# A fused attention and mixing kernel: loads, engine order and filler matmuls of the first batch changed

## The edit

- The four loads of k of pair 0, and those of pair 1, are shared between the two queues: SyncE's loads head 0 of both pairs, ScalarE's head 1. Before, SyncE's queue loaded pair 0 and ScalarE's pair 1. The early loads of q and v of pairs 2 and 3 swap places.
- `qsume`, the sum of q's exponentials with the constant 1e-09, was a scalar_tensor_tensor of `qsum` with itself (the larger of sum + 1e-09 and sum). Now `qsum` has a second column that holds 1e-09, set once, and a tensor_reduce adds the two columns. It runs in all batches.
- `warm` is new: small matmuls of the identity with itself on TensorE, 34 in all, written into a bank of PSUM that is free then. They stand before `kv` of pair 0 (16 of them) and at seven other places of the first batch's order.
- ScalarE, GpSimd, VectorE and TensorE have a new order of the first batch's steps; the high and low part of w_in's second half are each made and announced in two parts, and the low parts now come after the last `q_mul`.

```diff
         ksum, _ = place("ksum", [P, PAIRS])
         kinv, _ = place("kinv", [P, PAIRS])
         qmax, _ = place("qmax", [P, PAIRS, TT * 2])
-        qsum, _ = place("qsum", [P, PAIRS, TT * 2])
-        qsume, _ = place("qsume", [P, PAIRS, TT * 2])
+        qsum, _ = place("qsum", [P, 2, TT * 2, 2])
+        qsume, _ = place("qsume", [P, 2, TT * 2])
         qinv, _ = place("qinv", [P, PAIRS, TT * 2])
         stats, _ = place("stats", [P, TT, 6])
         muvar, _ = place("muvar", [P, TT, 2])
...
             return t.rearrange("p j (h d) -> p h j d", h=2)
 
 
+        def load_half(queue, d, src, landed, b, p, h):
+
+            queue.dma_start(d[:, h, 0:4], src[b, 2 * p + h, 0:SM, :].rearrange("(p j) d -> p j d", j=4)
+                            ).then_inc(landed, 16)
+            queue.dma_start(d[h * SR:(h + 1) * SR, :, 4, :], src[b, 2 * p:2 * p + 2, SM:S, :].rearrange("h p d -> p h d")
+                            ).then_inc(landed, 16)
+
         def load_full(queue, d, src, landed, b, p):
 
             for h in range(2):
...
                     nc.sync.dma_start(scratch[B, m * P:(m + 1) * P, bass.ts(b, SR)], us[:, m, SM:S]
                                       ).then_inc(st_u[m], 16)
 
-            load_k(nc.sync, 0, 0)
+            for p in range(2):
+                load_half(nc.sync, by_head(kfull(0, p)), k, ld_k[p], 0, p, 0)
             load_v(nc.sync, 0, 0)
             load_v(nc.sync, 0, 1)
             load_k(nc.sync, 0, 2)
             load_k(nc.sync, 0, 3)
+            load_q(nc.sync, 0, 2)
             load_v(nc.sync, 0, 2)
-            load_q(nc.sync, 0, 2)
+            load_q(nc.sync, 0, 3)
             load_v(nc.sync, 0, 3)
-            load_q(nc.sync, 0, 3)
             win_d = w_in.rearrange("(k p) n -> p k n", p=P)
             nc.sync.dma_start(win_full[:, :, G:2 * G], win_d[:, :, G:2 * G]).then_inc(ld_w["win_v"], 16)
             nc.sync.dma_start(b_raw[:, :], b_sg.rearrange("(a s) -> a s", a=1).to_broadcast([P, S])
...
                 last.then_inc(pe_wsg, 1)
 
 
+            def warm(bank, n, free=None):
+
+                if free is not None:
+                    pe.wait_ge(*free)
+                for _ in range(n):
+                    mm(psum[:, bank, 0:P], ident[:, :], ident[:, :], start=True, stop=True)
+
             pe.wait_ge(s_const, 4)
             pe.wait_ge(s_ones, 4)
             kmax_T(0, 0)
             kmax_B(0, 0)
+            warm(0, 16)
             kv(0, 0, first=True)
+            warm(0, 2)
             kmax_T(0, 1)
+            warm(0, 2)
             qT(0, 0)
             kmax_B(0, 1)
+            warm(4, 2)
+            kv(0, 1)
             qT(0, 1)
-            kv(0, 1)
+            warm(4, 2)
             x(0, 0)
             kv(0, 2)
             qT(0, 2, (qTl_ready.sem, qTl_ready.done(0, 1)))
             x(0, 1)
             kv(0, 3)
+            warm(5, 4, (xl_ready.sem, xl_ready.done(0, 0)))
             qT(0, 3, (xl_ready.sem, xl_ready.done(0, 0)))
+            warm(1, 3, (xl_ready.sem, xl_ready.done(0, 1)))
             x(0, 2, (xl_ready.sem, xl_ready.done(0, 1)))
+            warm(3, 3, (qTl_ready.sem, qTl_ready.done(0, 2)))
             x(0, 3)
-            pe.wait_ge(s_lo["win_v"], 1)
+            pe.wait_ge(s_lo["win_v"], 2)
             v_half(0, 0)
             turn_wsg(0)
             v_half(0, 1)
...
                 copy(halves(tmp_u[:, m % 2]), feat(W_SLOT[m])).then_inc(wc_ready.sem, 1)
 
 
-            load_k(nc.scalar, 0, 1)
+            for p in range(2):
+                load_half(nc.scalar, by_head(kfull(0, p)), k, ld_k[p], 0, p, 1)
             load_q(nc.scalar, 0, 0)
             load_q(nc.scalar, 0, 1)
             act.wait_ge(s_const, 4)
...
                 copy(wsg_hi[:, js, 0:SM], feat_bank(WSG_SLOT[js], 0))
                 copy(wsg_hi[:, js, SM:S], feat_bank(WSG_SLOT[js], 1)[:, 0:SR]).then_inc(hi_wsg, 1)
 
+            def win_v_h(part):
+                rows = slice(2 * part, 2 * part + 2)
+                act.wait_ge(ld_w["win_v"], 16)
+                copy(win_hi[:, rows, G:2 * G], win_full[:, rows, G:2 * G]).then_inc(s_hi["win_v"], 1)
+
             v_hi_(0, 0)
+            k_exp(0, 0)
+            v_hi_(0, 1)
+            q_exp(0, 0)
             v_4(0, 0)
-            v_hi_(0, 1)
-            k_exp(0, 0)
-            q_exp(0, 0)
             k_exp(0, 1)
+            q_exp(0, 1)
+            kv_h(0, 0)
             v_4(0, 1)
-            q_exp(0, 1)
+            qT_h(0, 0)
             v_hi_(0, 2)
-            qT_h(0, 0)
-            kv_h(0, 0)
-            v_4(0, 2)
-            v_hi_(0, 3)
-            qT_h(0, 1)
             k_exp(0, 2)
             q_exp(0, 2)
+            v_4(0, 2)
+            kv_h(0, 1)
+            qT_h(0, 1)
+            x_h(0, 0)
+            v_hi_(0, 3)
             k_exp(0, 3)
-            kv_h(0, 1)
-            x_h(0, 0)
-            act.wait_ge(ld_w["win_v"], 16)
-            copy(win_hi[:, :, G:2 * G], win_full[:, :, G:2 * G]).then_inc(s_hi["win_v"], 1)
             q_exp(0, 3)
             qT_h(0, 2)
             v_4(0, 3)
+            win_v_h(0)
             x_h(0, 1)
             kv_h(0, 2)
+            win_v_h(1)
             kv_h(0, 3)
             qT_h(0, 3)
             x_h(0, 2)
...
                 copy(wout_hi[:, :, :], wout_full[:, :, :]).then_inc(s_hi["wout"], 1)
 
             def small_weights():
-                act.wait_ge(s_zero, 1)
+                act.wait_ge(s_zero, 2)
                 act.wait_ge(ld_w["u"], 32)
                 for c in (0, 2, 3):
                     last = copy(u4[:, :, c * RANK:(c + 1) * RANK], u_raw[:, :])
...
                 pool.wait_ge(hi_wsg, js + 1)
                 sub(wsg_lo[:, js], wsg_full[:, js], wsg_hi[:, js]).then_inc(lo_wsg, 1)
 
+            q_sub(0, 0)
             v_lo_(0, 0)
-            q_sub(0, 0)
-            v_lo_(0, 1)
             k_lo_(0, 0)
             q_sub(0, 1)
             k_lo_(0, 1)
             q_mul(0, 0)
-            v_lo_(0, 2)
+            v_lo_(0, 1)
             q_mul(0, 1)
             q_sub(0, 2)
+            v_lo_(0, 2)
             k_lo_(0, 2)
             q_sub(0, 3)
+            q_mul(0, 2)
             v_lo_(0, 3)
-            q_mul(0, 2)
             k_lo_(0, 3)
-            pool.wait_ge(s_hi["win_v"], 1)
-            sub(win_lo[:, 0:2, G:2 * G], win_full[:, 0:2, G:2 * G], win_hi[:, 0:2, G:2 * G])
             q_mul(0, 3)
-            sub(win_lo[:, 2:KT, G:2 * G], win_full[:, 2:KT, G:2 * G], win_hi[:, 2:KT, G:2 * G]
-                ).then_inc(s_lo["win_v"], 1)
+            for part in range(2):
+                rows = slice(2 * part, 2 * part + 2)
+                pool.wait_ge(s_hi["win_v"], part + 1)
+                sub(win_lo[:, rows, G:2 * G], win_full[:, rows, G:2 * G], win_hi[:, rows, G:2 * G]
+                    ).then_inc(s_lo["win_v"], 1)
             pool.wait_ge(s_hi["win_u"], 1)
             sub(win_lo[:, :, 0:G], win_full[:, :, 0:G], win_hi[:, :, 0:G]).then_inc(s_lo["win_u"], 1)
             for j in range(TT):
...
 
             def q_sum(b, p):
                 dve.wait_ge(qexp_ready.sem, qexp_ready.done(b, p))
-                ve.tensor_reduce(qsum[:, p], per_head(qfull(b, p)), AX.X, ALU.add).then_inc(qsum_ready.sem, 1)
+                ve.tensor_reduce(qsum[:, p % 2, :, 0], per_head(qfull(b, p)), AX.X, ALU.add).then_inc(qsum_ready.sem, 1)
                 dve.wait_ge(qsum_ready.sem, qsum_ready.done(b, p))
-                ve.scalar_tensor_tensor(out=qsume[:, p], in0=qsum[:, p], scalar=EPS_SM, in1=qsum[:, p], op0=ALU.add,
-                                        op1=ALU.max).then_inc(qsume_ready.sem, 1)
+                ve.tensor_reduce(qsume[:, p % 2], qsum[:, p % 2], AX.X, ALU.add).then_inc(qsume_ready.sem, 1)
                 dve.wait_ge(qsume_ready.sem, qsume_ready.done(b, p))
-                ve.reciprocal(qinv[:, p], qsume[:, p]).then_inc(qinv_ready.sem, 1)
+                ve.reciprocal(qinv[:, p], qsume[:, p % 2]).then_inc(qinv_ready.sem, 1)
 
             def sub(o, a, hi):
                 return ve.tensor_tensor(o, a, hi.bitcast(F32), ALU.subtract)
...
                 sub(t1s[rows, :], psum[rows, T1_BANK, :], t1s[rows, :]).then_inc(t1l_ready.sem, 1)
 
 
+            ve.memset(qsum[:, :, :, 1], EPS_SM).then_inc(s_zero, 1)
             ve.memset(u_raw[0:SR, 4, :], 0.0).then_inc(s_zero, 1)
-            dve.wait_ge(s_zero, 1)
+            dve.wait_ge(s_zero, 2)
             for t in (v_both, v_both0):
                 ve.memset(t[:, :, 1, :, P:P + 2].bitcast(F32), 0.0)
                 ve.memset(t[:, :, 0, 0:4, P:P + 2].bitcast(F32), 1.0)
...
             k_max(0, 2)
             q_sum(0, 0)
             k_max(0, 3)
+            kv_inv(0, 0)
             q_sum(0, 1)
             k_colmax(0, 1)
-            kv_inv(0, 0)
-            k_sub(0, 2)
             kv_l(0, 0)
             q_max(0, 2)
+            k_sub(0, 2)
             k_sub(0, 3)
             qT_l(0, 0)
             kv_inv(0, 1)
...
             qT_l(0, 1)
             kv_l(0, 1)
             x_l(0, 0)
```

(4 more changed lines are left out.)

## The computation

```python
def _attn_ref(q, k, v):                      # (8, 8, 576, 64) each
    q_s = np.exp(q - np.max(q, axis=-1, keepdims=True))
    q_s = q_s / (np.sum(q_s, axis=-1, keepdims=True) + 1e-09)
    k_s = np.exp(k - np.max(k, axis=2, keepdims=True))
    k_s = k_s / (np.sum(k_s, axis=2, keepdims=True) + 1e-09)
    kv = np.einsum('bhsd,bhse->bhde', k_s, v)
    return np.einsum('bhsd,bhde->bhse', q_s, kv)

def _moe_ref(x, w_in, g_ln, w_sg, b_sg, w_out):
    u, v = split(gelu(x @ w_in))
    v_n = layernorm(v) * g_ln
    v_s = np.einsum('ts,bsd->btd', w_sg, v_n) + b_sg[None, :, None]
    return x + (u * v_s) @ w_out

def _moe2_ref(x, U, V, w_ch1, w_ch2):
    u = x + (x.transpose(0, 2, 1) @ U @ V).transpose(0, 2, 1)
    return u + np.maximum(u @ w_ch1, 0.0) @ w_ch2
```

## The kernel as it stood

| what | value |
|---|---|
| median of 3 runs | 1419.31 us (1417.71 to 1420.46) |
| time of the profiled execution | 1417.81 us |
| its span in the profile | 1416.0 us |
| TensorE busy | 1375.5 us, 97% of the span |
| VectorE, ScalarE, GpSimd busy | 941.8, 676.9, 695.1 us |
| TensorE busy from 0 to 10 us of the span | 0.50 us |
| from 10 to 20 us | 4.24 us |
| from 20 to 30 us | 8.65 us |
| from 30 to 40 us | 7.45 us |

### One profiled run, no edit

One profiled execution on the slowest core, in us unless ns is written; L12 is line 12 of the kernel. 1 busy time (PEld: TensorE's weight loads), 2 busy tenths in 40 slices (PEclk: granted clock), 3 DMA queues, 4 the chain that ended last, 5 costly groups with the idle time before them and its releaser, 6 DMA issues.

```text
span 1416.0 us, 20571 instructions
## 1 busy us (share of the span) xinstructions
PE 1375.5 (97%) x7545; PEld 1205.9 (85%) x7545; DVE 941.8 (67%) x1497; ACT 676.9 (48%) x1124; POOL 695.1 (49%) x504
## 2 busy tenths in 40 slices
PE   5999999999999999999999999999999999999997
PEld 4898989999999989897888888888888888888886
DVE  7777979797878788763345656755675555755554
ACT  5656565655655556543344334443354333543332
POOL 6584646364554727332573445634465355733320
PEclk9999999999999999999999999999999999999999
DMA  8523131313132232033333212241211510112111
GB/s 191 127 47 99 38 95 35 87 44 84 53 75 70 61 83 56 34 90 108 120 89 124 85 31 60 60 149 60 60 52 38 179 59 31 60 55 94 60 45 59
DMA packets 202558, 107.87 MB, mean 76 GB/s; under 512 B 138560, under 2 KB 179648, under 8 KB 201472
## 3 DMA queue, kind: packets, MB, share of 16 engines
q1 hardware_dynamic: 198464, 106.06, 26.4%
q10 hardware_dynamic: 4032, 0.98, 0.4%
HBM read 88.12 MB, written 18.87 MB: 76 GB/s over the span
## 4 chain that ended last, share of the span: by engine, by line
PE 85%; DVE 6%; POOL 3%; SPq 3%; DMA 1%; ACT 1%; issue 1%; DVEq 0%
PE psum L749 17%; PE psum L995 9%; PE psum L997 9%; PE psum L996 9%; PE psum L929 7%; PE psum L932 7%; PE psum L931 7%; PE psum L737 3%; PE psum L739 3%; PE psum L738 3%; SPq L481 1%; DVE y_lo L1895 1%; SPq L487 1%; PE psum L724 1%; DMA q_full<-in_q 1%; PE psum L789 1%
## 5 line engine op out<-in xcount | busy, mean ns | idle before, releaser
L1620 POOL TENSOR_TENSOR w_lo<-w_full,w_hi 128x768 fp32r<-128x768 f32 (+1 forms) x72 | 177.3, 2465 | 160.6 <-ACT w_hi L1178 159.9
L2110 DVE TENSOR_TENSOR r_buf<-psum,r_buf 128x512 f32<-128x512 f32 x260 | 178.7, 689 | 79.9 <-PE psum L997 72.8
L995 PE MATMUL psum<-hid_hi,w_hi 128*128 128x512 f32 x576 | 225.6, 392 | 0.2 <-DVE hid_lo L2082 0.2
L997 PE MATMUL psum<-hid_hi,w_lo 128*128 128x512 f32 x576 | 224.5, 390 | 0.0
L996 PE MATMUL psum<-hid_lo,w_hi 128*128 128x512 f32 x576 | 224.3, 389 | 0.0
L1178 ACT ACTIVATE hid_full<-psum 128x512 f32<-128x512 f32 x128 | 76.6, 598 | 232.1 <-PE psum L932 232.1
L929 PE MATMUL psum<-ub_hi,w_hi 128*128 128x512 f32 x448 | 176.3, 394 | 0.0
L932 PE MATMUL psum<-ub_hi,w_lo 128*128 128x512 f32 x448 | 174.6, 390 | 0.0
L931 PE MATMUL psum<-ub_lo,w_hi 128*128 128x512 f32 x448 | 174.5, 389 | 0.0
L1405 ACT ACTIVATE hid_hi<-hid_full 128x512 fp32r<-128x512 f32 x128 | 79.6, 630 | 145.4 <-DVE hid_full L2100 118.2
L2082 DVE SCALAR_TENSOR_TENSOR hid_lo<-hid_full,hid_hi 128x512 fp32r<-128x512 f32 x128 | 91.9, 718 | 58.3 <-ACT hid_hi L1405 58.2
(11 more groups left out here) (174 smaller groups left out, 3371.2 us busy)
## 6 DMA issues: line engine op xcount, KB each, us to landing
w_full<-in_moe_w_ch SPq DMA_DIRECT2D x40, 512.0 KB, 3.6
w_full<-in_moe_w_ch SPq DMA_DIRECT2D x40, 256.0 KB, 2.7
v_full<-in_v SPq DMA_DIRECT2D x64, 128.0 KB, 2.7
u_scratch<-us SPq DMA_DIRECT2D x32, 256.0 KB, 2.0
r_buf<-u_scratch SPq DMA_DIRECT2D x16, 512.0 KB, 9.0
out_dram<-obuf SPq DMA_DIRECT2D x8, 1024.0 KB, 7.7
k_full<-in_k SPq DMA_DIRECT2D x62, 128.0 KB, 2.7
q_full<-in_q SPq DMA_DIRECT2D x60, 128.0 KB, 2.6
```

The source lines that it names most:

```text
L995: mm(o, w2_hi[:, s, r, wc], hid_hi[:, s, r, ch], start=(fresh and r == 0), stop=False)
L997: last = mm(o, w2_lo[:, s, r, wc], hid_hi[:, s, r, ch], start=False, stop=(full and r == 1))
L1620: return nc.gpsimd.tensor_tensor(o, a, hi.bitcast(F32), ALU.subtract)
L2110: ve.tensor_tensor(r[:, n, ch, :], psum[:, n, :], r[:, n, ch, :], ALU.add).then_inc(e_ready.sem, 1)
```

## Timing with the edit

Run time stayed within half a per cent, down by 0.35%.

| kernel | median | runs | ratio to before, 95% interval |
|---|---|---|---|
| before | 1419.51 us | 6 (1417.71 to 1420.46) | 1 |
| changed | 1413.88 us | 6 (1412.74 to 1416.46) | 0.9965 [0.9955, 0.9975] |

The kernel is 5 us faster by the ratio, 5.6 us by the medians. The profiled execution of the changed kernel took 1415.01 us, with a span of 1413.2 us: against the 1416.0 us of before that is only 2.8 us, because each profile shows one execution. The changed kernel's profiled one was slower than its median, that of before was faster than its own. Each ratio is to the kernel before as it ran beside that experiment.

The account below looks back on a forecast made before the run. The prediction took the first 43 us, the only stretch where TensorE idles long, as what the change acts on. 4.1 + 2.0 + 1.5 - 0.6 = 7.0 us off 1419.3 gave 1412.3 us, range 1407 to 1418 us.

Parts of the forecast that it names:

- `v_half` starts 4.1 us earlier: First batch: `v_half` starts near 38.8 us instead of 42.93 us, 4.1 us gained.
- 1.3 us was estimated: Start of first batch: both queues load pair 0 of k, bringing the first maxima about 1.3 us forward.
- said to end near 38.5 us: First batch: GpSimd's some 26 us of densely packed work ends near 38.5 us instead of 39.9 us.
- The small matmuls hold the clock up, 2 us more: At `v_half`, which began at clock 0.50: if the small matmuls hold the clock up, 2 us more gained.
- The shorter `qsume` reaches TensorE where it waits for `q_mul`, 0.4 us a batch, 1.5 us in all: Later batches: shorter `qsume` helps only where `qT` waits for `q_mul`, about 0.4 us a batch, 1.5 us in all.
- 0.6 us of the gain is lost at new waits: New waits on w_sg and GpSimd: 0.6 us of the gain taken as lost.
- The 16 small matmuls put `kv` off (the other side): Before pair 0's `kv`: they last 7 us, `kv` slips to 18 us, clock stays low, 1421 us; no separate chance.
- The 6.1 us of start and clock: First batch: the 4.1 us from `v_half` starting earlier and the 2.0 us from the higher clock.

Follow-up runs that it names:

- with early loads: Changed kernel with batch 1's k, v and q loads of pairs 0 and 1 issued before those of w_out, U and V: 1412.46 us, ratio 0.9963.

## Afterwards

### Why the prediction was right

**Main cause.** The change gained 5.0 us by the ratio, and the gain comes from q's constant, the sum `qsume` with 1e-09, now made by a tensor_reduce. What the loads, the order and the small matmuls add to it can't be told from nothing. With the reduce alone the kernel before went to 1413.99 us, ratio 0.9963 [0.9949, 0.9977]; the whole change has 0.9965 [0.9955, 0.9975]; all of the change but the reduce has 0.9993 [0.9982, 1.0004]. The old `qsume`, a scalar_tensor_tensor with two inputs from SBUF, works for 0.17 us but waited until GpSimd's running instruction was over: it took 0.68 us in the median and 2.17 us at most before, and all 32 end 0.02 to 0.05 us behind an instruction of GpSimd. The reduce reads one input and takes 0.17 to 0.18 us all 32 times, 31 of them in the middle of an instruction of GpSimd; a scalar_tensor_tensor with one input from PSUM isn't held up either, 0.34 to 0.35 us all 32 times. In every later batch this wait was on the path: at 265.46 us of the kernel before `qsume` takes 1.12 us, until GpSimd's `q_mul` of the pair before is over, GpSimd then stands idle 0.35 us for it, and TensorE waits 0.41 us for the last q. With the reduce GpSimd does both `q_mul` back to back:

```profile
262.25 0.17 DVE L1889 TENSOR_REDUCE qsume<-qsum 128x10 f32<-128x20 f32 x1
...
262.07 2.48 POOL L1641 TENSOR_TENSOR q_full<-q_full,qinv 128x640 f32<-128x640 f32 x2
...
264.61 0.66 PE L699 MATMUL psum<-ident,q_full 128*128 128x128 f32 x4
```

and TensorE's wait is gone (the third row has no idle time before it). From 60 to 600 us TensorE waited seven times for `q_mul` before, once in each later batch, 2.8 us in all, and never with the reduce alone; seven waits of 0.3 us for VectorE's low part of q came in their place, but the lead still grew from 2.7 us at 106 us to 5.3 us at 578 us, by one step in nearly every batch. The Trainium skill, "SBUF — State Buffer", section "SBUF: two separate sides", says that VectorE and GpSimd share a port pair which is taken whole for an instruction, and that a VectorE instruction with two SBUF inputs needs it against a GpSimd instruction that reads SBUF; the traces agree, the reduce with one input at 0.174 us included.

Point by point:

- *`v_half` starts 4.1 us earlier.* Right: 4.36 us. k's maximum is 1.68 us earlier where 1.3 us was estimated, though with the loads of before it came 0.4 and 0.6 us earlier in two other executions by itself. What it waits for is a little different: GpSimd's low part of w_in, said to end near 38.5 us, ended at 37.51 us, and the last wait, until 37.59 us, was for VectorE's low part of q.
- *The small matmuls hold the clock up, 2 us more.* Right at that place: the lead goes from 4.36 to 6.23 us within the first dozen matmuls, the clock is 1.00, and without them it is 0.54 to 0.60 there. Wrong as a gain, and in its sign: with the small matmuls alone the kernel before became slower, ratio 1.0011 [1.0002, 1.0020], although it was 2.6 us ahead at 52 us. The changed kernel without them had 0.9951 [0.9936, 0.9966].
- *The shorter `qsume` reaches TensorE where it waits for `q_mul`, 0.4 us a batch, 1.5 us in all.* The mechanism and the 0.4 us are right, the sum isn't: there is one such wait in each of the seven later batches, 0.34 to 0.41 us long, and they make 2.8 us, with which the forecast would have been 8.3 us. The lead in the traces grew by about as much, 2.6 us with the reduce alone and 3.0 us with the reduce in batches 1 to 7. By its median the latter gained 4.3 us, ratio 0.9970 [0.9958, 0.9982], which is 2.6 to 6.0 us.
- *0.6 us of the gain is lost at new waits.* Mis-sized the other way: in the trace the lead falls from 6.2 us at 52 us to 2.6 us at 206 us. 1.4 us of this go by 106 us. TensorE, now early, stands 1.45 us before batch 1's first q, until GpSimd's `wout_lo` is done, and VectorE's 1.78 us wait for batch 1's q, which was issued no earlier than before, holds that chain back; loading q sooner brought it 1.0 us forward. The other 2.2 us go at three places, near 114, 176 and 190 us, by 0.6, 1.3 and 0.3 us. The kernels without added matmuls lose nothing at any of them, the five with 34 more matmuls in TensorE's program lose at all three. A DMA queue brings each engine its program in packets of 16 KB, and at the first two places such a packet falls on a load that VectorE waits for: on q, where its wait is 2.28 us and 1.28 us with the reduce alone, and on k, which takes 2.75 to 3.30 us in all five kernels and 1.58 to 1.66 us in the four without. A packet lies among the loads of q ahead of the third place too, at 180.1 us. So it is the small matmuls that lose again the lead that they bought: against the changed kernel without them the changed one is 2.7 us ahead at 52 us and 1.6 us behind at 206 us.
- *The 16 small matmuls put `kv` off (the other side).* Not so: they took 6.07 us, not 7 us, since their spacing fell from 0.213 to 0.111 us on the way, and `kv` started 1.0 us earlier than before. Without them it would have started 0.2 us earlier still (15.61 against 15.84 us).

So the 5.6 us lie near the predicted 7.0 us by luck, because two errors cancelled: 2.8 us too little for the reduce (1.5 against 4.3 us) and 3.0 us too little for what the first batch loses again (0.6 against 3.6 us), by these measurements. The 6.1 us of start and clock were nearly the whole of the forecast, and most of them is given back. The terms don't add up exactly, for what the first batch keeps depends on the rest: 6.2 - 3.6 + 4.3 would be 6.9 us, and all of the change but the reduce kept only 1.0 us, [-0.6, 2.6] by its interval.

**Open.** That a load can land over 1 us late where it meets a 16 KB packet is seen in nine traces, and in both groups of kernels: further on, at 193 us, it is a k of the four kernels without added matmuls that takes 2.85 to 2.99 us against 1.55 to 1.61 us. What these packets cost in the median isn't measured. The run meant to price them alone, with 34 matmuls of 8 columns put first, delayed the first batch by 5.6 us of itself, so its 1419.85 us prices nothing. Whether the change without its small matmuls is faster than with them is not settled: the intervals overlap. For the same reason it stays open whether the new loads and order add something to the reduce when there are no small matmuls: 6.9 us, [4.8, 9.1], with them against 5.3 us, [3.3, 7.2], for the reduce alone. The gap between the 2.8 us of waits and the 4.3 us of the median isn't explained either; the interval of the latter covers it.

### What to carry to other kernels

A tiny VectorE instruction with two SBUF inputs in a chain that alternates with GpSimd costs what is left of GpSimd's instruction; give it one input (here a constant as a second column and a reduce) and look for its spread of durations, not its mean. A lead won early is worth only what the next transfers and the next unbroken chain of another engine let through: follow it instruction by instruction through the trace before counting it. Filler matmuls buy clock where they stand and lengthen the engine's program: everything behind them meets its code loads at other moments, and here two of these fell on loads that were waited for. And multiply a wait by the number of batches before it goes into a sum.

### What the hardware showed that was not expected

- A float32 matmul of 8 columns took as long as one of 128: 68 instructions in 14.67 us are 0.216 us each, against 0.213 us for the small matmuls of 128 columns at the low clock. Each of the 68 has a weight load of 128x128 of its own, and these loads took 14.58 us. Nor did the clock rise behind them: the first product of `kv` took 0.59 us there, 0.58 us at the low clock of before and 0.36 us behind the matmuls of 128 columns. Narrow matmuls are no cheap filler.
- The clock column reads 1.00 in the first 36 us of the kernel before, where four transpositions of q take 1.11 us; in the changed kernel, at the high clock, they take 0.60 us. Early in a trace the spacing of the matmuls tells the clock, the column does not.
- The clock fell for a few us at different places in different profiled executions: it is 0.88 over 626 to 640 us in the changed kernel and 1.00 there with early loads, 0.59 over 94 to 98 us with early loads and 1.00 there in the changed kernel. One such fall costs about 1.5 us of lead, as much as several of the effects looked for here.
- A 16 KB packet of an engine's program (queue q8) takes 0.9 to 2.1 us of one DMA engine, and a load in flight with it can land over 1 us late.
